# Two and two instead of one and one: the order of the matrix products in a tuned two-layer MLP

## The edit

Only the list of steps changes. Before, every hidden step from t = 3 on is followed by one project step. After, project steps are put in only behind a hidden step of odd t, and then two of them.

```diff
@@ -692,7 +692,8 @@
                 waiting.append(t)
                 if t == 4 and block < BLOCKS - 1:
                     self.steps.append(("load_x", block + 1))
-                if len(waiting) > AHEAD2:
+                if t % 2 and len(waiting) > AHEAD2:
+                    self.steps.append(("project", block, waiting.pop(0)))
                     self.steps.append(("project", block, waiting.pop(0)))
             if block < BLOCKS - 1:
                 self.steps.append(("cut_x", block + 1))
```

## What the kernel has to compute

```python
def _moe2_ref(x, w_in, w_out):          # x 4608 x 512, w_in 512 x 2048, w_out 2048 x 512
    h = x @ w_in                        # the first matrix
    beta = 1.0
    neg = h <= -beta
    pos = h >= beta
    g = np.where(pos, h, np.where(neg, 0.0, (h + beta) ** 2 / (4.0 * beta)))
    return (g @ w_out).astype(np.float32)   # the second matrix

def reference(**kwargs):
    ...
    attn_out = _attn_ref(**attn_kwargs)
    x = attn_out.transpose(0, 2, 1, 3).reshape(B * S, H * D)
    x = _moe_ref(x=x, **moe_kwargs)         # the gated MLP
    return _moe2_ref(x=x, **moe2_kwargs)    # the ramp MLP
```

## Baseline

| | |
|---|---|
| time, median of 3 | 1593.64 us |
| the profiled execution's own time | 1592.99 us |
| its span in the trace | 1591.2 us |
| TensorE matmul busy | 1546.2 us, 97% of the span |
| VectorE, ScalarE, GpSimd busy | 44%, 38%, 27% |
| granted clock, mean | 0.993; 1.00 in the stretches of the ramp MLP looked at (from 792 us on) |
| longest waits of TensorE, by the view of waits | 14.5, 6.1, 4.8 us; at line 753 (the ramp MLP) one of 4.6 us, at its start |
| a matmul of the ramp MLP, mean of its record | 389 to 398 ns |
| four hidden steps in a row: ScalarE starts "over" (L803) at | 1501.29, 1504.02, 1506.75, 1509.48 us |
| one hidden step amid the block: last matmul of the bank starts, GpSimd starts g3l for 1.29 us | 1353.12, 1357.24 us |

### Its profile

One profiled execution on the slowest core, in us unless ns is written; L12 is line 12 of the kernel. 1 busy time (PEld: TensorE's weight loads), 2 busy tenths in 40 slices (PEclk: granted clock), 3 DMA queues, 4 the chain that ended last, 5 costly groups with the idle time before them and its releaser, 6 DMA issues.

```text
span 1591.2 us, 25461 instructions
## 1 busy us (share of the span) xinstructions
PE 1546.2 (97%) x10232; PEld 1320.5 (83%) x10232; DVE 701.6 (44%) x1433; ACT 604.1 (38%) x1203; POOL 423.8 (27%) x410
## 2 busy tenths in 40 slices
PE   4999999999999999999899999999999999999998
PEld 2898888989888898899888888888888888888887
DVE  3565555656556565655554223232323323232322
ACT  3433343333433333332355434343433434343432
POOL 2432232312223232232155222222221222222221
PEclk8999999999999999999999999999999999999999
DMA  9524342343332432222340101010100101010000
GB/s 314 168 83 142 113 130 96 110 146 110 128 127 94 131 109 85 81 84 80 132 123 14 53 1 53 0 54 1 53 1 14 40 1 53 0 54 1 27 1 27
DMA packets 101462, 120.66 MB, mean 76 GB/s; under 512 B 8160, under 2 KB 81888, under 8 KB 101344
## 3 DMA queue, kind: packets, MB, share of 16 engines
q1 hardware_dynamic: 101344, 119.03, 22.6%
HBM read 100.14 MB, written 18.87 MB: 75 GB/s over the span
## 4 chain that ended last, share of the span: by engine, by line
PE 50%; DMA 0%; ACT 0%; issue 0%; ACTq 0%
PE bank L753 25%; PE acc L753 25%; DMA out<-o_sb 0%; ACT o_sb L822 0%; ACTq L55 0%
## 5 line engine op out<-in xcount | busy, mean ns | idle before, releaser
L874 POOL TENSOR_TENSOR g3l<-g,g3h 128x512 fp32r<-128x512 f32 x144 | 186.1, 1292 | 578.4 <-ACT g3h L810 578.4
L605 POOL TENSOR_TENSOR yl<-y,yh 128x288 fp32r<-128x288 f32 x192 | 154.8, 806 | 458.4 <-ACT yh L463 457.5
L277 PE MATMUL bank<-a_hi,g_hi 128*128 128x288 f32 x768 | 239.2, 311 | 16.9 <-DVE g_lo L536 14.5
L277 PE MATMUL bank<-a_lo,g_hi 128*128 128x288 f32 x768 | 227.2, 296 | 0.0
L277 PE MATMUL acc<-yh,woh 128*128 128x288 f32 x768 | 227.1, 296 | 0.0
L277 PE MATMUL bank<-a_hi,g_lo 128*128 128x288 f32 x768 | 226.8, 295 | 0.0
L277 PE MATMUL acc<-yh,wol 128*128 128x288 f32 x768 | 226.6, 295 | 0.0
L753 PE MATMUL acc<-wo3l,g3h 128*128 128x512 f32 x576 | 226.4, 393 | 0.0
L277 PE MATMUL acc<-yl,woh 128*128 128x288 f32 x768 | 226.0, 294 | 0.0
L753 PE MATMUL acc<-wo3h,g3h 128*128 128x512 f32 x576 | 226.0, 392 | 0.0
L753 PE MATMUL acc<-wo3h,g3l 128*128 128x512 f32 x576 | 224.0, 389 | 0.0
(11 more groups left out here) (84 smaller groups left out, 2439.0 us busy)
## 6 DMA issues: line engine op xcount, KB each, us to landing
w_raw<-w_gate SPq DMA_DIRECT2D x48, 512.0 KB, 3.6
w_raw<-w_val SPq DMA_DIRECT2D x48, 512.0 KB, 4.5
k_in<-kT SPq DMA_DIRECT2D x16, 576.0 KB, 6.8
q_in<-qT SPq DMA_DIRECT2D x16, 576.0 KB, 7.5
x_scratch<-x SPq DMA_DIRECT2D x16, 576.0 KB, 3.3
out<-o_sb SPq DMA_DIRECT2D x36, 256.0 KB, 2.1
v_in<-v_rows SPq DMA_DIRECT2D x8, 1024.0 KB, 5.6
x_raw<-x_scratch SPq DMA_DIRECT2D x8, 1024.0 KB, 5.4
```

The source lines that it names most:

```text
L277: done = e.matmul(out, a, b, start=first and c == 0, stop=last and c == n - 1)
L605: e.tensor_tensor(yl[s % YH][:, :], y[s % 3][:, :], yh[s % YH][:, :].bitcast(F32), ALU.subtract).then_inc(sems["yl"], 1)
L874: e.tensor_tensor(gl[h % GH][:, :], g[h % 2][:, :], gh[h % GH][:, :].bitcast(F32), ALU.subtract).then_inc(sems["gl"], 1)
```

## Timing with the edit

New time over old: 0.9985, so close to no change.

The change makes the kernel faster by 2.6 us: 1591.14 us against 1593.78 us, medians of 22 runs each, ratio 0.9985 with a 95% interval of 0.9978 to 0.9991. The forecast was 1586.0 us and a range of 1583.4 to 1591.0; the sign is right, the size is about a third of what was forecast.

What follows compares the result with a forecast made beforehand. TensorE bounds the ramp MLP; fewer switches save 0.78 to 1.02 us a block, 7.0 to 9.2 us over 9 blocks. With one new wait, 1593.64 - 8.0 + 0.4 = 1586.0 us, range 1583.4 to 1591.0.

Steps and rivals of the forecast that it cites:

- project steps: Ramp MLP, project steps that now follow a project step: six a block save 0.04 us each.
- the one wait: First block, project 1 comes ahead of g3l of tile 1, ready at 801.73 us: about 0.4 us lost, once.
- the step that failed: Ramp MLP: six hidden steps a block save 0.09 us each; six lone ones may fall from 2.81 to 2.77 us.
- the vector engines idle as well as busy: Ramp MLP, block's edge: a step behind its own kind is short, 2.72 us, whether vector engines are idle or busy.
- the rival: Ramp MLP: short distance belongs to block's edges, not the missing switch; 1594.0 us without waits; chance within 0.2% 0.15.
- the seven waits: First block: all seven second projects wait 0.4 us, 2.8 us in all, for 1596.4 us; chance of slower 0.03.
- within 0.2%: Whole kernel: time changes by no more than 0.2%; chance 0.15.

## Review

### Why the prediction was right in direction and wrong in size

**The main cause of the measured gain.** A hidden step is 12 matmuls of the first matrix, a project step 12 of the second, and a step's length is the distance from its first matmul to the next step's. TensorE has no wait from the second block on; what it pays for is the switch between the two products, behind which the first matmuls start farther apart, by up to 9 ns each (224 to 236 ns, later 226.7). The change cuts the switches of a block from 26 to 14. A project step behind another takes 2.720 us, behind a hidden step 2.758 us; 54 of them save 2.1 us, and 54 hidden steps that now follow a hidden step save 0.015 us each, 0.8 us. Less 0.4 us for one wait that is 2.5 us, against 2.6 us measured. That the switch itself costs was shown by doubling it: with each step cut into halves that alternate, with no wait ahead of the second half, both halves of a project step took 1.388 us where 1.360 is half of an unbroken one, and the ramp MLP took 803.3 us in place of 800.8 us.

**Right: project steps.** The prediction said that six a block would save 0.04 us each. They save 0.038 us.

**Right: the one wait.** It forecast 0.4 us in the first block, where the second project step of the first pair comes ahead of its tile. The trace shows 0.41 us, and no other new wait.

**Wrong: hidden steps, the step that failed.** The prediction said that six hidden steps a block fall from 2.81 to 2.72 us, and perhaps six more to 2.77 us: 4.9 to 7.0 us of its sum. They fell to 2.80 and stayed at 2.815 us, 0.8 us in all. It had taken 2.72 us from the three hidden steps in a row at a block's start, and put the difference down to their being in a row. But those read the weight tiles first_wih and first_wil, all others wih and wil. Two things differed, and only one was seen. When every hidden step read the first tiles, with order and vector work as in the kernel after, they took 2.73 and 2.77 us and the kernel 1585.3 us. That this is near the forecast of 1586.0 doesn't support it: with the same tiles and the order before, the kernel took 1589.8 us, so the order was worth 4.5 us of it and the tiles the rest. A hidden step behind its own kind saved 0.047 us there, not 0.09.

**Also misread.** The prediction said that a step behind its own kind is short with the vector engines idle as well as busy. Its three project steps (8.16 us from 1489.44 on) had VectorE busy 51% and ScalarE 41% of the time, its three hidden steps (8.17 us from 1500.37 on) 45% and 62%. Neither stretch was idle; that the vector engines don't set the length was shown by the exchange of tiles, beside the same vector work.

**What made them long.** The moving tiles xh and xl started 32 bytes past a multiple of 64 in their partition, wih and wil at a multiple. With a gap of 32 bytes, after which all started at a multiple of 64, the hidden steps fell to 2.75 and 2.76 us, and the time to 1588.6 us with the order before and 1585.5 us with the order after (1593.9 and 1591.1 without the gap). With a gap that made the project steps unlike instead, those grew from 2.72 to 2.80 us and the time to 1599.4 us. Three compact tiles in place of one, another place for wih, and other weights of the same kind of start left the steps at 2.80 and 2.815 us: 1591.3, 1591.1 and 1590.7 us.

By the Trainium skill, page "SBUF — State Buffer", section "Operand start alignment", a float32 operand must start at a multiple of 4 bytes, a rule on what is legal; both starts here are legal, and the runs show that between two legal starts 0.05 to 0.08 us of a step of 2.8 us were at stake.

**The range and the rival.** For "no change" the prediction had named a rival: the short steps belong to the block's edge and not to the missing switch. It was nearly right for the hidden steps, though not for the reason given (it is their tile), and wrong for the project steps; of the seven waits that it put behind a slower kernel, one came. The truth lay between the two: 1591.14 us is just outside the range, and the change of 0.17% is the case "within 0.2%" that got a chance of 0.15, too little for a doubt that one look at the tiles' names would have raised.

**Left open.** What in TensorE loses time behind a switch; how much it loses depends on the tiles, for a project step behind a hidden step with wih from 0.007 us with its own weight tiles shifted to 0.050 us with the first tiles and x shifted. Whether it is the load of the weights or the stream that suffers from unlike starts. And why a hidden step with wih keeps 0.026 us over one with the first tiles when all starts are alike modulo 64: those of wih and x still lay 64 bytes apart modulo 128, those of the short steps did not, and no kernel here changed that alone.

### What to carry to other kernels

Where an engine never waits, read the distances between starts, and before two of them are compared, check that the rows name the same tiles; here a length taken from one pair of tiles and used for another turned a term of 0.8 us into one of 4.9 to 7.0 us. If like matmuls differ in length by tile, look at where in a partition the tiles start: a gap of 32 bytes brought twice what reordering brought. Grouping products of one kind was worth at most 0.05 us a switch avoided (0.015 and 0.038 us here), least where unlike starts already made the steps long, and asks for a look at the first steps of the stage, where the producers lag.

### What the runs showed of the hardware that was not expected

- At a granted clock of 1.00 the shortest step of 12 of these 128x512 matmuls was 2.720 us, a mean distance between starts of 226.7 ns. Behind a switch from a hidden to a project step the first eight distances were 224 to 236 ns, the last four 226.7 (means of 96 steps, kernel before). The Trainium skill, page "TensorE: Matmul & The Clock Gate", section "Back-to-back issue gap", has N / 2.4 + 2.5 ns for an isolated warm matmul, which gives an estimate of 215.8 ns for 512 columns, and about 131 ns for a sustained stream; no step here came down to either, and the measured 226.7 ns is what counts.
- Weights and moving tile that start 32 bytes apart modulo 64 bytes: 233.3 ns a matmul (2.800 us / 12), whichever of the two is the odd one. Tiles alike modulo 64 and 64 bytes apart modulo 128: 228.9 ns (2.746 us / 12).
- During three hidden steps in a row (8.17 us) VectorE, ScalarE and GpSimd were busy 45%, 62% and 32% of the time, against 31%, 40% and 26% over the whole ramp MLP, and the steps were still among the shortest (2.72 us), so the vector engines' traffic did not visibly slow the matmuls.
